# Windowed attention and two dense layers on one core: another place for the heads before the turn, and tile loops written out

### Which function is being tuned?

```python
B, H, S, D = 4, 8, 768, 64            # n_mem 8, chunk 32
scores = scale * q_c @ k_full.T       # 32 x 64 for a head and a chunk
a = exp(scores - max); a = a / (sum(a) + 1e-9)
out[:, :, c] = a @ v_full
x = out.transpose(0, 2, 1, 3).reshape(3072, 512)
h = x @ w_in;  x = maximum(0.01 * h, h) @ w_out         # d_ff 2048
h = x @ w2_in                                            # d_ff 2048
g = (a0 + a1 h + a2 h^2 + a3 h^3) / (1 + |b0||h| + |b1| h^2 + 1e-6)
return g @ w2_out
```

### Which lines change?

Three things are changed.

First, the heads are laid out so that VectorE's block transpose, which turns each block of 32 partitions by 32 columns on its own, does what four transposes of TensorE did. In `scores` a quarter of the output partitions now holds a head of a set of four (`j`) rather than a chunk; the bank is the set (`st`), the column the chunk. Which 64 rows of the array serve a product is `(j + st) % 2`. In `values` the 64 contraction rows belong to a chunk of a pair of chunks (`c2`), which chooses the bank too, and the 64 result columns are written as two runs of 32. The rows of `w_in` are permuted on the host to match. `normalise` writes `probs`, and `nc.vector.transpose` writes `probs_t`; `save_heads` and `save_heads_low` now read `probs_t` in SBUF and not PSUM.

Second, `turn_heads` leaves TensorE's list: 24 times four transposes. On VectorE it stands behind `normalise`, a step earlier than TensorE had it. In the prologue six `keep_warm` matmuls more stand at two places, and `save_heads_low(1)` moves ahead of `normalise(2)`.

Third, the four machine loops on TensorE, ScalarE and VectorE (one in each phase) become Python loops, so that their bodies are written out three times and twice. SyncE's loops stay.

```diff
-                for pair in range(PAIRS):
-                    for par in range(2):
-                        for ch in range(CPG):
+                for cc in range(CPG):
+                    col = (cc % 2) * 2 + cc // 2
+                    for st in range(SETS):
+                        for j in range(SLOTS):
                             last = nc.tensor.matmul(
-                                psum[CHUNK * ch:CHUNK * (ch + 1), at.bank + par, KEYS * pair:KEYS * (pair + 1)],
-                                q_of(c % 2, pair, par, ch), k_of(c % 2, pair, par, ch), start=True, stop=True)
+                                psum[CHUNK * j:CHUNK * (j + 1), at.bank + st, KEYS * col:KEYS * (col + 1)],
+                                q_of(c % 2, st, j, cc), k_of(c % 2, st, j, cc), start=True, stop=True)
...
+    def half_of(st, j):
+        return (j + st) % 2
...
+                for st in range(SETS):
+                    for cp in range(2):
+                        for c2 in range(2):
+                            for j in range(SLOTS):
+                                q0 = (st * 2 + cp) * P + j * CHUNK
+                                last = nc.tensor.matmul(
+                                    at.values_at[CHUNK * j:CHUNK * (j + 1), c2, st, :, cp, :],
+                                    at.probs_t[DH * c2:DH * (c2 + 1), q0:q0 + CHUNK],
+                                    v_of(c % 2, st, j, cp, c2), start=True, stop=True)
                 last.then_inc(heads_ready, 1)
-
-            def turn_heads(g, at):
-
-                pe.wait_ge(normalised, g + 1)
-                for pair in range(PAIRS):
-                    last = nc.tensor.transpose(psum[:, at.bank, P * pair:P * (pair + 1)],
-                                               at.probs[:, P * pair:P * (pair + 1)], ident[:, :])
-                last.then_inc(turned, 1)
...
-            turn_heads(0, first_att[0])
-            keep_warm(2)
+            keep_warm(4)
             first_values(2)
-            turn_heads(1, first_att[1])
-            keep_warm(4)
-            turn_heads(2, first_att[2])
-            keep_warm(8)
+            keep_warm(14)
...
-            with pe.Fori(0, TILES // 2 - 1) as i:
+            for i in range(0, TILES // 2 - 1):
...
-                nc.scalar.copy(x_hi[:, b, :, P * gi:P * (gi + 1)], at.turned).then_inc(xh_ready, 1)
+                to = x_hi[:, b, :, P * gi:P * (gi + 1)].rearrange("p k (e n) -> p e k n", e=2)
+                nc.scalar.copy(to, at.heads_tv).then_inc(xh_ready, 1)
...
+            def turn_heads(g, at):
+
+                dve.wait_ge(normalised, g + 1)
+                nc.vector.transpose(at.heads_t, at.probs).then_inc(turned, 1)
...
                             normalise(g0 + VALUES_AT[f], loop_att[VALUES_AT[f]])
-                        if f in TURN_AT:
-                            save_heads_low(g0 + TURN_AT[f], TURN_AT[f], (tp + 1) % 2, loop_att[TURN_AT[f]])
+                            turn_heads(g0 + VALUES_AT[f], loop_att[VALUES_AT[f]])
+                        if f in SAVE_AT:
+                            save_heads_low(g0 + SAVE_AT[f], SAVE_AT[f], (tp + 1) % 2, loop_att[SAVE_AT[f]])
...
-            with dve.Fori(0, TILES // 2 - 1) as i:
+            for i in range(0, TILES // 2 - 1):
```

More of the change, by code:

```diff
@@ L39 @@
 P = 128
-PAIRS = HEADS // 2
+SETS, SLOTS = 2, 4
 CPG = P // CHUNK
+DHALVES = DH // CHUNK
 TILE = 384
@@ L67 @@
 VALUES_AT = {f + 2: g for f, g in SCORES_AT.items()}
-TURN_AT = {f + 3: g for f, g in SCORES_AT.items()}
+SAVE_AT = {f + 3: g for f, g in SCORES_AT.items()}
 def build(nc, groups, weights, coef, ident_in, out):
@@ L107, in build @@
     probs = part(HEADS * KEYS)[0]
-    probs_t = part(PAIRS * P)[0]
+    probs_t = part(HEADS * P // 2)[0]
     scaled = part(TILE)[0]
@@ L200, in __init__ @@
             self.bank, self.probs, self.probs_t = bank, probs, probs_t
[L201 to L209, removed]
+            self.heads_t = probs_t
+            self.scores = psum[:, bank:bank + 2, 0:CPG * KEYS].rearrange("p s (c k) -> p s c k", k=KEYS)
+            self.values = psum[:, bank:bank + 2, 0:2 * SETS * DH].rearrange("p e (x r) -> p e x r", r=CHUNK)
+            self.values_at = psum[:, bank:bank + 2, 0:2 * SETS * DH].rearrange(
+                "p e (s h c r) -> p e s h c r", s=SETS, h=DHALVES, r=CHUNK)
+            self.probs_s = probs.rearrange("p (s c k) -> p s c k", s=SETS, k=KEYS)
+            self.probs_k = probs.rearrange("p (a e k) -> p a e k", e=2, k=KEYS)
+            self.heads = probs.rearrange("p (e x r) -> p e x r", e=2, r=CHUNK)
+            self.heads_tv = probs_t.rearrange("p (e k n) -> p e k n", e=2, k=KT)
+            self.max_v = st[:, 0, :].rearrange("p (s c) -> p s c", s=SETS)
+            self.sums = st[:, 1, :]
+            self.sums_v = st[:, 1, :].rearrange("p (e a) -> p a e", e=2)
+            self.safe = st[:, 2, :]
+            self.safe_v = st[:, 2, :].rearrange("p (b c) -> p b c", c=2)
+            self.inv = st[:, 3:5, :].rearrange("p a n -> p (a n)")
+            self.inv_v = self.inv.rearrange("p (b h c) -> p b h c", h=DHALVES, c=2)
+            self.inv_b = self.inv.rearrange("p (e x) -> p e x", e=2)
     assert KEYS == DH
@@ L428, in transpose_probs @@
                 pe.wait_ge(exp_ready, g + 1)
-                for pair in range(PAIRS):
-                    last = nc.tensor.transpose(psum[:, at.bank, P * pair:P * (pair + 1)],
-                                               at.probs[:, P * pair:P * (pair + 1)], ident[:, :])
+                for a in range(2 * SETS):
+                    last = nc.tensor.transpose(psum[:, at.bank, P * a:P * (a + 1)],
+                                               at.probs[:, P * a:P * (a + 1)], ident[:, :])
                 last.then_inc(transposed, 1)
@@ L605, in _ @@
             tile_b(0, 1, False)
-            with pe.Fori(1, TILES // 2 - 1) as i:
+            for i in range(1, TILES // 2 - 1):
                 tile_b(i, 0, False)
@@ L732, in _ @@
             tile_b(0, 1, False)
-            with act.Fori(1, TILES // 2 - 1) as i:
+            for i in range(1, TILES // 2 - 1):
                 tile_b(i, 0, False)
@@ L745, in shift_scores @@
                 if tp == 0 and gi == 0:
-                    edge = at.by_head[0:CHUNK, :, :, N_MEM:N_MEM + LEFT]
+                    edge = at.scores[:, :, 0, N_MEM:N_MEM + LEFT]
                 if tp == 1 and gi == GPT - 1:
-                    edge = at.by_head[P - CHUNK:P, :, :, KEYS - RIGHT:KEYS]
+                    edge = at.scores[:, :, CPG - 1, KEYS - RIGHT:KEYS]
                 if edge is not None:
@@ L905, in _ @@
             tile_b(0, 1, False)
-            with dve.Fori(1, TILES // 2 - 1) as i:
+            for i in range(1, TILES // 2 - 1):
                 tile_b(i, 0, False)
@@ L927, in windows @@
         full = np.concatenate([m, ctx], axis=3)
-        return full.reshape(BATCH, PAIRS, 2, n_groups, CPG, KEYS, DH)
-    qg = q.reshape(BATCH, PAIRS, 2, n_groups, P, DH).transpose(0, 3, 2, 5, 1, 4)
-    kg = windows(k, mem_k).transpose(0, 3, 2, 6, 1, 4, 5)
-    vg = windows(v, mem_v).transpose(0, 3, 2, 5, 1, 4, 6)
+        return full.reshape(BATCH, HEADS, n_groups, CPG, KEYS, DH)
+    slots = np.array([[SLOTS * (p // 2) + 2 * (p % 2) + (r + p // 2) % 2 for r in range(2)] for p in range(HEADS // 2)])
+    qg = q.reshape(BATCH, HEADS, n_groups, P, DH)[:, slots].transpose(0, 3, 2, 5, 1, 4)
+    kg = windows(k, mem_k)[:, slots].transpose(0, 3, 2, 6, 1, 4, 5)
+    vg = windows(v, mem_v).reshape(BATCH, SETS, SLOTS, n_groups, 2, 2, KEYS, DH).transpose(0, 3, 4, 6, 1, 5, 2, 7)
     groups = np.concatenate([a.reshape(GROUPS, P, -1) for a in (qg, kg, vg)], axis=2)
@@ L937, in slices @@
         return np.stack([a, w_out.reshape(NF, P, D_MODEL)], axis=1).reshape(HALVES, P, D_MODEL)
-    weights = np.concatenate([slices(inputs["moe_w_in"], inputs["moe_w_out"]),
+    w_in = inputs["moe_w_in"].reshape(SETS, SLOTS, DHALVES, CHUNK, D_FF).transpose(0, 2, 1, 3, 4).reshape(D_MODEL, D_FF)
+    weights = np.concatenate([slices(w_in, inputs["moe_w_out"]),
                               slices(inputs["moe2_w_in"], inputs["moe2_w_out"])])
```

70 lines of the change are left out of this document (31 added, 39 removed).

### What did one profiled run look like?

The page is one execution under the profiler, slowest core; times in us unless marked ns, Lnnn a source line. Parts: engine busy times, 40 slices in busy tenths (PEclk is TensorE's granted clock), DMA queues, the critical chain, the costliest instruction groups (busy, mean ns, idle before and its releaser), DMA issues.

```text
span 1163.3 us, 23737 instructions
## 1 busy us (share of the span) xinstructions
PE 1152.6 (99%) x9077; PEld 1080.8 (93%) x9077; DVE 715.2 (61%) x1363; ACT 562.5 (48%) x1154; POOL 125.5 (11%) x132
## 2 busy tenths in 40 slices
PE   8999999999999999999999999999999999999998
PEld 7999999999999999999999999999999899999996
DVE  4544334434344344343326888888887888888887
ACT  2323223332232232322226676676767767676765
POOL 5871120211202111100000000000000000000000
PEclk9999999999999999999999999999999999999999
DMA  8552434325525354320586001020201002020000
GB/s 290 203 179 84 149 128 155 129 79 175 173 85 171 100 181 116 130 66 2 216 306 236 39 12 71 1 82 1 82 1 44 40 0 81 0 81 1 28 1 28
DMA packets 43017, 114.76 MB, mean 99 GB/s; under 512 B 4897, under 2 KB 5025, under 8 KB 42913
## 3 DMA queue, kind: packets, MB, share of 16 engines
q1 hardware_dynamic: 42912, 113.33, 28.4%
HBM read 77.66 MB, written 35.65 MB: 97 GB/s over the span
## 4 chain that ended last, share of the span: by engine, by line
PE 97%; DMA 1%; DVE 1%; issue 1%; POOL 0%; ACT 0%; SPq 0%; DVEq 0%; ACTq 0%
PE psum L480 15%; PE psum L482 15%; PE psum L481 15%; PE psum L495 8%; PE psum L496 8%; PE psum L497 8%; PE psum L514 7%; PE psum L515 7%; PE psum L513 7%; PE psum L444 1%; PE psum L422 1%; PE psum L454 1%; PE psum L430 1%; PE psum L461 1%; DMA raw<-weights_in 1%
## 5 line engine op out<-in xcount | busy, mean ns | idle before, releaser
L480 PE MATMUL psum<-x_hi,w_hi 128*128 128x384 f32 x1024 | 343.7, 336 | 1.4 <-issue 1.4
L482 PE MATMUL psum<-x_hi,w_lo 128*128 128x384 f32 x1024 | 344.0, 336 | 0.0
L481 PE MATMUL psum<-x_lo,w_hi 128*128 128x384 f32 x1024 | 343.0, 335 | 0.0
L787 DVE TENSOR_TENSOR scratch<-psum,scratch 128x384 f32<-128x384 f32 x128 | 71.4, 558 | 273.2 <-ACT scratch L633 272.4
L633 ACT ACTIVATE scratch<-psum 128x384 f32<-128x384 f32 x128 | 62.8, 491 | 289.7 <-PE psum L482 288.4
L480 PEld LDWEIGHTS psum<-x_hi,w_hi 128*128 128x128 f32 x1024 | 192.3, 188 | 7.9 <-issue 2.0
L481 PEld LDWEIGHTS psum<-x_lo,w_hi 128*128 128x128 f32 x1024 | 192.2, 188 | 5.4
L482 PEld LDWEIGHTS psum<-x_hi,w_lo 128*128 128x128 f32 x1024 | 192.1, 188 | 0.0
L495 PE MATMUL psum<-g_hi,w_hi 128*128 128x384 f32 x512 | 179.4, 350 | 0.0
L496 PE MATMUL psum<-g_lo,w_hi 128*128 128x384 f32 x512 | 171.7, 335 | 0.0
L497 PE MATMUL psum<-g_hi,w_lo 128*128 128x384 f32 x512 | 171.6, 335 | 0.0
(11 more groups left out here) (61 smaller groups left out, 1405.3 us busy)
## 6 DMA issues: line engine op xcount, KB each, us to landing
scratch<-groups_in SPq DMA_DIRECT2D x24, 768.0 KB, 5.1
raw<-weights_in SPq DMA_DIRECT2D x64, 256.0 KB, 4.1
scratch<-groups_in SPq DMA_DIRECT2D x24, 512.0 KB, 4.4
w_hi_scratch<-w_high SPq DMA_DIRECT2D x32, 256.0 KB, 4.1
w_lo_scratch<-raw SPq DMA_DIRECT2D x32, 256.0 KB, 4.4
w_hi<-w_hi_scratch SPq DMA_DIRECT2D x32, 256.0 KB, 3.6
w_lo<-w_lo_scratch SPq DMA_DIRECT2D x32, 256.0 KB, 4.3
x_hi_scratch<-x_hi SPq DMA_DIRECT2D x8, 768.0 KB, 3.4
```

Of the source, the lines that this page charges most:

```text
L480: nc.tensor.matmul(bank, hi, x_hi[:, b, k, :], start=(k == 0), stop=False)
L481: nc.tensor.matmul(bank, hi, x_lo[:, b, k, :], start=False, stop=False)
L482: last = nc.tensor.matmul(bank, lo, x_hi[:, b, k, :], start=False, stop=(k == KT - 1))
```

### What were the times without the change?

| what | value |
| --- | --- |
| median of the runs | 1166.28 us |
| the profiled execution, its own time | 1165.09 us |
| its span from the first to the last instruction | 1163.3 us |
| TensorE busy | 1152.6 us (99%), 9077 matmuls |
| VectorE busy | 715.2 us (61%) |
| ScalarE busy | 562.5 us (48%) |
| GpSimd busy | 125.5 us (11%), all before 480 us |
| DMA | 114.76 MB, mean 99 GB/s |

### What happened to the run time?

Run time went down by 0.79%.

The changed kernel takes 1158.62 us, the median of seven runs (1153.76 to 1161.20); seven runs of the kernel before have the median 1167.18 us. The ratio is 0.9921, 95% interval 0.9906 to 0.9936: faster, by 0.8%, which is 9.2 us by the ratio and 8.6 us between the medians, and not by the 11.9 us that were forecast. The time lies in the range of 1152 to 1160 us, but 4.2 us above the number predicted (0.9 us of it because the kernel before, too, has a higher median with seven runs than with the three that the forecast started from). The seven runs are not one heap: three have a granted clock of 1.000 over the whole execution and take 1153.8 to 1155.4 us, four have 0.997 and take 1158.6 to 1161.2 us. The forecast met the first kind; the median fell on the second.

What follows compares the result with a forecast made beforehand. TensorE's instruction list was taken as the bound (97% of the chain). 12.5 us off (9.7 + 2.8) and 0.3 + 0.3 on gave 11.9 us less, span 1151.4, expected time 1154.4 us, range 1152 to 1160 us.

Steps and rivals of the forecast that it cites:

- the two large terms: Over the whole kernel: 9.7 us off for the turn leaving TensorE and 2.8 us off for the written-out loops.
- the forecast's upper end of 1160 us: Top of the whole kernel's range, set by TensorE waiting for the heads and the prologue's upper end.
- The turn: TensorE in the tiles: without the four transposes each of 21 turns saves 0.46 us, 9.7 us in all.
- Rival 4: Turn worth more than its starts show, ScalarE and VectorE sparing PSUM, edge groups shorter: 1 to 2 us less, 1152.8 us; 9%.
- The loops: Ends of the loop bodies: writing them out removes holes of 1.9 us in phase A and 0.9 in B, 2.8 us.
- The transpose: VectorE behind `normalise`: 0.7 us, hidden in idle time in a tile, so it costs nothing there.
- The saving of the heads: `save_heads_low` before the next `gemm1`: slack falls from 0.9 to 0.4 us, 14 possible waits, 0.3 us on.
- rival 2: TensorE waits for the heads' low part at half of 14 places by 0.7 us: 5 us back, 1159 us; 11%.
- The forecast's own sign of being wrong: Scores spread over 1.4 us or more, or TensorE's waits for `x_lo` or `issue` summing to over 3 us.
- Scores and values: TensorE's `scores` and `values` in the new layout: same pieces and sizes, priced at 0.
- rival 1: The 64-row halves collide in one PSUM bank in the new `scores`: 17.4 us more, 1171.8 us; 8%.
- The prologue: Before the first `gemm1`: shorter way through VectorE against two more instructions there, +0.3 us, ends -0.3 and +1.3.

Runs made afterwards that it cites:

- e7: The changed kernel with 6 instead of 14 unread matmuls at the end of the prologue: 1160.09 us, ratio 0.9956.
- e6: The changed kernel with TensorE's idle places in the prologue filled with unread matmuls, 22 at the end: 1156.07 us, ratio 0.9916.
- e2: The changed kernel with the machine loops put back, so only the layout and VectorE's transpose: 1163.60 us, ratio 0.9982 to the kernel before.
- e3: The changed kernel with 22 instead of 14 unread matmuls at the end of the prologue: 1154.59 us, ratio 0.9903.
- e9: The changed kernel once more, unaltered, on the chip of three later runs: 1156.85 us, ratio 0.9904.

### Why was the prediction right, and where it was not?

The bound, the path and the two large terms were right. That the median lies inside the range is luck in part: the forecast's upper end of 1160 us stood for waits inside the tiles, and the median came up there mainly by the prologue, as far as the traces show, to which the forecast had given 1.3 us at most. One of the seven executions (1161.2 us) lies above the range.

**The turn.** Forecast 0.46 us a turn and 9.7 us; measured 0.47 from the lengths of the tiles, 7 tiles by 1.4 us, 9.8 us. All of it arrives on the path, as the step said. Rival 4, which held a turn to be worth more than its starts show, has no support.

**The loops.** Forecast 2.8 us, measured 2.9 alone (1.9 to 4.2 by the interval). The argument that written-out code runs without holes held. What the forecast did not see is that the price of the branch belongs to the program it stands in: with the new layout and the old loops a hole of 3.9 us appears on VectorE, in the one execution that was traced. Next to a kernel with that layout the written-out loops are worth more than 2.8 us.

**The transpose.** Forecast 0.7 us and hidden: 0.712 us, and VectorE is idle behind it for 2.1 us in a tile. The Trainium skill's figure in "VectorE: DVE Perf Modes", section on the three transpose paths, is 311 ns for 128x128 in bf16, and the estimate from four of these was 1.24 us; the trace has 0.71 us for the whole 128 x 512 in float32, so the four don't add up by it.

**The saving of the heads.** The mechanism was named (two inputs in SBUF stretched while GpSimd works, 14 places, 0.4 us of slack) and mis-sized: I took 0.3 us, because the median of L790 was undisturbed. But the duration of another instruction at other places says little: GpSimd's splits follow the same loads and fall on `save_heads_low` at 9 of 18 places in tiles 1 to 6 and stretch it to 1.05 us or more. The slack was read rightly: a stretch from 0.69 to 1.05 us stays within 0.4 us and makes no wait, and only those of 1.74 and 1.09 us in tile 0 and of 1.77 in tile 5 reached TensorE. In the profiled execution they cost 1.4 us in tile 0 and 1.1 in tile 5, less 0.2 that tile 0 had lost before (75.51 against 75.35 us): 2.3 us, about half of rival 2. The forecast's own sign of being wrong, waits for `x_lo` or `issue` of more than 3 us on TensorE, was missed narrowly here, with 2.8, and passed in the trace of e7 with 5.9.

**Scores and values.** Priced at 0, and 0.78 us a group now against 0.79. The rule of the Trainium skill, "TensorEngine Tiling (Array Packing)", section on restrictions and gotchas, says that different row tiles cannot use one PSUM bank at a time. With the price that rival 1 gave it from the rows it made 1171.8 us, and it is not borne out: with both halves writing one bank, each in other quarters, no piece starts later. No run here has both halves in the same bank and the same quarter at once, so what the rule says of that stays open.

**The prologue.** This is the term that failed. Forecast +0.3 us, ends -0.3 and +1.3. The profiled execution has +0.7 (25.49 against 24.76 us), and it is one with the full clock; in five other traces with this chain the first `gemm1` starts at 26.96 (e6) and at 27.6 to 28.3 us (e2, e3, e7, e9), 2.2 to 3.5 us later than before. VectorE's chain in the profiled execution:

```profile
17.34 0.69 DVE L781 TENSOR_TENSOR first<-psum,stats 128x512 f32<-128x512 f32 x1 [1.25 <-PE psum L464]
18.06 0.71 DVE L788 STREAM_TRANSPOSE first<-first 128x512 f32<-128x512 f32 x1
18.70 0.85 DVE L794 TENSOR_TENSOR x_lo<-scratch,x_hi 128x512 fp32r<-128x512 f32 x1
...
20.18 0.52 DVE L771 TENSOR_SCALAR stats<-stats 128x8 f32<-128x8 f32 x1
...
20.90 0.89 DVE L794 TENSOR_TENSOR x_lo<-first,x_hi 128x512 fp32r<-128x512 f32 x1
...
22.43 0.71 DVE L788 STREAM_TRANSPOSE scratch<-first 128x512 f32<-128x512 f32 x1
23.83 1.60 DVE L794 TENSOR_TENSOR x_lo<-scratch,x_hi 128x512 fp32r<-128x512 f32 x1 [0.69 <-ACT x_hi L634]
```

The step counted two instructions more on VectorE at 0.7 us each. It left out that all three subtractions of the prologue now read SBUF twice, while GpSimd splits weights without a pause, that the load of the third group's values can land up to 3 us later (23.28 in e9, where it was 20.47 in the profiled execution), and that a start that is 2 to 3 us late brings a hole around which TensorE's clock can fall to its lower level. The changed kernel's executions with 0.997 are 3.2 to 7.4 us above those with 1.000, enough for the whole distance of the median from the forecast. None of those four was traced itself, so that their time goes this way is argued from the traces of e2, e3, e7 and e9; why one execution falls into it and the next does not stays open. I had written the idle time down as "under 1 us" and drew nothing from it.

**The sum of the profiled execution.** 9.8 + 2.9 off, 2.3 + 0.7 on: 9.7 us against 9.8 us measured.

### What carries over to other kernels?

Read the price of an instruction that leaves a saturated TensorE from the starts around it, not from its duration; this gave two terms within 5%. When an operand moves from PSUM to SBUF, look at which other engine works in SBUF at that very place in the list, and which of the two starts first, since a mean or a median over other places hides it. And take the prologue as a chain of its own: it has loads, a clock and no slack, executions of one program differed by up to 7 us there and behind it, and a handful of them is needed to see it.

### What did the runs show of the hardware?

- A subtraction of 128 x 512 on VectorE takes 0.63 to 0.69 us with one input in PSUM whatever GpSimd does. With both in SBUF it takes 0.69 us if no instruction of GpSimd runs when it starts (68 of 68 in the seven traces with this source). If one does, it ends 0.53 to 0.65 us after that instruction (100 of 100), which makes it up to 1.78 us long. Even an addition on 8 columns goes from 0.17 to 1.25 us.
- VectorE's block transpose of 128 x 512 in float32 takes 0.71 us to SBUF and 0.73 us to PSUM.
- Both 64-row halves of the array may write one PSUM bank in different quarters of the partitions, at no cost seen.
- Behind a taken branch an engine stood still for 0.4 to 3.9 us, sometimes a second time a few microseconds later.
- The lower level of TensorE's clock (1.2 GHz) showed in some traces in the first 35 us, in e2 also at 905 to 910 us, and at the very end of a span: stretches of 5 us with a mean down to 0.66, each behind or around a place where TensorE had been idle for part of the time. Executions with quite similar holes kept 2.4 GHz; what decides is open.
- TensorE also stood still for 0.2 to 1.2 us with no releaser in the middle of the second group's `values`, in code without a branch, more in some executions than in others.
